# Low parts of q and k move from VectorE to GpSimd in an attention and two mixtures of experts

## The diff under test

The subtractions that make the low parts of q and k go from VectorE's queue to GpSimd's: four ahead of GpSimd's loop, and the one of step s+4 in iteration s, ahead of the packing of the sink weights of step s. The scale of the scores moves from the exponential to the evacuation of q, so that the maximum is reduced with a negated output and needs no operation after it; the masking value is fitted to that. Two clearings of `ks_hi` and `ks_lo` go.

```diff
+            def qk_lo(s):
+                half, par = s % 2, (s // 2) % 2
+                pool.wait_ge(qk_rounded, s + 1)
+                pool.tensor_tensor(qs_lo[:, s % 2, :, :], qT[:, s % 2, :, :], qs_hi[:, s % 2, :, :], ALU.subtract)
+                pool.tensor_tensor(ks_lo[:, 2 * half:2 * half + 2, par, :], kT[:, s % 2, :, :],
+                                   ks_hi[:, 2 * half:2 * half + 2, par, :], ALU.subtract).then_inc(qk_split, 1)
+
+            for s in range(4):
+                qk_lo(s)
             for s in range(STEPS):
+                if s + 4 < STEPS:
+                    qk_lo(s + 4)
                 if with_sinks(s):
                     pool.wait_ge(exp_done, s + 1)
...
-                act.activation(qT[:, c % 2, :, :], ps[:, 7, 0:256].rearrange("p (a n) -> p a n", a=2), ACT.Copy)
+                act.activation(qT[:, c % 2, :, :], ps[:, 7, 0:256].rearrange("p (a n) -> p a n", a=2), ACT.Copy,
+                               scale=SCALE)
...
-                                          bias=negmax[:, c % 2, l:l + 1], scale=SCALE,
+                                          bias=negmax[:, c % 2, l:l + 1],
...
-            dve.memset(ks_hi[:, :, 1, :].bitcast(f32), 0.0)
-            dve.memset(ks_lo[:, :, 1, :].bitcast(f32), 0.0)
...
-            def qk_lo(i, c):
-                half, par = c % 2, (c // 2) % 2
-                dve.wait_ge(qk_rounded, lin(i, 4, c + 1))
-                dve.tensor_tensor(qs_lo[:, c % 2, :, :], qT[:, c % 2, :, :], qs_hi[:, c % 2, :, :], ALU.subtract)
-                dve.tensor_tensor(ks_lo[:, 2 * half:2 * half + 2, par, :], kT[:, c % 2, :, :],
-                                  ks_hi[:, 2 * half:2 * half + 2, par, :], ALU.subtract).then_inc(qk_split, 1)
...
-                dve.tensor_reduce(maxs[:, par, :], sc[:, par, :, 0:columns(4 * i + c)], AX.X, ALU.max) \
-                   .then_inc(max_done, 1)
-                dve.wait_ge(max_done, lin(i, 4, c + 1))
-                dve.tensor_scalar(negmax[:, par, :], maxs[:, par, :], -SCALE, None, ALU.mult).then_inc(negmax_done, 1)
+                dve.tensor_reduce(negmax[:, par, :], sc[:, par, :, 0:columns(4 * i + c)], AX.X, ALU.max, negate=True) \
+                   .then_inc(negmax_done, 1)
...
             mask_max(0, 0)
-            qk_lo(0, 2)
             mask_max(0, 1)
-            qk_lo(0, 3)
...
                         mask_max(i, c + 2, between=lambda: sink_evacuate(i, c))
-                    if not final:
-                        qk_lo(i, c + 4)
                     if not (begin and c == 0):
                         x_evacuate(i, c - 1)
```

More of the change, by code:

```diff
@@ L16 @@
 MASKED = -8.0e9
+LOWEST = -1.0e9
 def attention_moe_moe(nc, q, k, v, n_sink, window, modality_id, w_gate1, modality_bias, w1a, w2a,
@@ L180, in attention_moe_moe @@
         negmax = take("negmax", [PART, 2, HH])
-        maxs = take("maxs", [PART, 2, HH])
         psums = take("psums", [PART, 4, HH])
@@ L286, in attention_moe_moe @@
         masked = sem("masked")
-        max_done = sem("max_done")
         negmax_done = sem("negmax_done")
@@ L1166, in _ @@
             link(dve.tensor_scalar(sinkcap[:, :, :], sink_iota[:, :, :], scal[:, 2:3], None, ALU.is_lt))
-            link(dve.tensor_scalar(sinkcap[:, :, :], sinkcap[:, :, :], KEEP - MASKED, MASKED, ALU.mult, ALU.add))
+            link(dve.tensor_scalar(sinkcap[:, :, :], sinkcap[:, :, :], KEEP - LOWEST, LOWEST, ALU.mult, ALU.add))
             def cap_near_sinks(par):
@@ L1170, in cap_near_sinks @@
                                               in1=okay[:, par, :], op0=ALU.is_lt, op1=ALU.max))
-                link(dve.tensor_scalar(cap[:, par, :], okj[:, par, :], KEEP - MASKED, MASKED, ALU.mult, ALU.add))
+                link(dve.tensor_scalar(cap[:, par, :], okj[:, par, :], KEEP - LOWEST, LOWEST, ALU.mult, ALU.add))
             cap_near_sinks(0)
-            qk_lo(0, 0)
-            qk_lo(0, 1)
             x_flat = x_rows[:, :, :].rearrange("p m n -> p (m n)")
@@ L1233, in _ @@
             last.then_inc(sinks_ready, 1)
-            link(dve.tensor_scalar(cap[:, 2:4, :], okay[:, :, :], KEEP - MASKED, MASKED, ALU.mult, ALU.add))
+            link(dve.tensor_scalar(cap[:, 2:4, :], okay[:, :, :], KEEP - LOWEST, LOWEST, ALU.mult, ALU.add))
             def split_sink_values():
```

## The computation

```python
def _attn_ref(q, k, v, n_sink, window):            # B, H, S, D = 2, 8, 768, 64
    scale = 1.0 / np.sqrt(D)
    scores = scale * np.matmul(q, k.transpose(0, 1, 3, 2))
    pos = np.arange(S)
    is_sink = pos[None, :] < int(n_sink)            # 4
    rel = pos[:, None] - pos[None, :]
    in_window = (rel >= 0) & (rel < int(window))    # 128
    scores = np.where(is_sink | in_window, scores, -1000000000.0)
    scores = scores - np.max(scores, axis=-1, keepdims=True)
    a = np.exp(scores)
    a = a / (np.sum(a, axis=-1, keepdims=True) + 1e-09)
    return np.matmul(a, v)

def reference(...):
    x = attention rows, (B * S, H * D)
    x = _moe_ref(x, ...)        # gate, one expert for each token
    return _moe2_ref(x, ...)    # all experts, mixed by normalised weights
```

## The kernel as it stood

| what | value |
|---|---|
| time, median of 3 runs | 1371.56 us (1371.56 to 1377.67) |
| the profiled execution's own time | 1373.39 us |
| its span | 1371.8 us |
| PE busy over the span | 1342.6 us (98%) |
| DVE, ACT, POOL busy over the span | 697.7, 446.3, 413.9 us |
| PE, DVE, ACT, POOL busy between 25 and 50 us | 22.64, 23.30, 22.15, 2.79 us |
| PE, DVE, ACT, POOL busy between 75 and 100 us | 23.75, 22.50, 23.00, 1.74 us |
| granted TensorE clock between 0 and 125 us | 1.00 |

### Its profile

One profiled execution on the slowest core, in us unless ns is written; L12 is line 12 of the kernel. 1 busy time (PEld: TensorE's weight loads), 2 busy tenths in 40 slices (PEclk: granted clock), 3 DMA queues, 4 the chain that ended last, 5 costly groups with the idle time before them and its releaser, 6 DMA issues.

```text
span 1371.8 us, 21258 instructions
## 1 busy us (share of the span) xinstructions
PE 1342.6 (98%) x7295; PEld 1193.1 (87%) x7296; DVE 697.7 (51%) x1296; ACT 446.3 (33%) x871; POOL 413.9 (30%) x596
## 2 busy tenths in 40 slices
PE   8999899999998999999999999999999999999997
PEld 7988588888887888888999998888999998888996
DVE  8885761333746454444445454444444454444443
ACT  6986342422433331222223131222223132212221
POOL 3100111114206451433416051433415051533431
PEclk9999999999999999999999999999999999999999
DMA  7440461130300111010101111010101111010111
GB/s 142 112 101 33 170 252 39 46 122 24 115 25 7 47 47 31 31 32 31 31 31 31 46 46 31 31 31 31 31 31 31 46 46 31 31 31 31 31 46 46
DMA packets 96942, 73.46 MB, mean 54 GB/s; under 512 B 45504, under 2 KB 78304, under 8 KB 96896
## 3 DMA queue, kind: packets, MB, share of 16 engines
q1 hardware_dynamic: 92560, 62.20, 14.9%
q0 software_dynamic: 3968, 10.65, 2.2%
q10 hardware_dynamic: 368, 0.02, 0.0%
HBM read 62.48 MB, written 10.23 MB: 53 GB/s over the span
## 4 chain that ended last, share of the span: by engine, by line
PE 70%; DVE 1%; POOL 1%; issue 0%; ACT 0%; POOLq 0%; DVEq 0%; ACTq 0%
PE ps L2183 37%; PE ps L2158 32%; PE ps L2103 0%; POOL w_lo L751 0%; PE ps L2089 0%; DVE h_lo L1609 0%; ACT w_hi L993 0%; DVE mix L1584 0%; DVE t_u L1621 0%; POOLq L58 0%; PE ps L2112 0%; DVE t_c L1635 0%; PE ps L2119 0%; POOL out_dram L820 0%; DVE t_u L1640 0%
## 5 line engine op out<-in xcount | busy, mean ns | idle before, releaser
L2158 PE MATMUL ps<-x_hi,w_hi 128*128 128x384 f32 x896 | 301.1, 336 | 2.9 <-DVE t_u L1621 1.6
L1651 DVE SCALAR_TENSOR_TENSOR acc<-ps,mix,acc 128x512 f32<-128x512 f32 x180 | 135.2, 751 | 329.1 <-PE ps L2183 329.1
L2183 PE MATMUL ps<-w_hi,h_hi 128*128 128x512 f32 x768 | 300.7, 392 | 0.0
L2183 PE MATMUL ps<-w_hi,h_lo 128*128 128x512 f32 x768 | 300.1, 391 | 0.0
L2183 PE MATMUL ps<-w_lo,h_hi 128*128 128x512 f32 x768 | 299.9, 390 | 0.0
L2158 PE MATMUL ps<-x_hi,w_lo 128*128 128x384 f32 x896 | 299.8, 335 | 0.0
L2158 PE MATMUL ps<-x_lo,w_hi 128*128 128x384 f32 x896 | 299.6, 334 | 0.0
L751 POOL TENSOR_TENSOR w_lo<-w_raw,w_hi 128x256 fp32r<-128x256 f32 x224 | 157.2, 737 | 89.0 <-ACT w_hi L993 89.0
L2183 PEld LDWEIGHTS ps<-w_hi,h_hi 128*128 128x128 f32 x768 | 144.6, 188 | 33.3 <-DVE h_lo L1609 5.3
L2158 PEld LDWEIGHTS ps<-x_hi,w_hi 128*128 128x128 f32 x896 | 168.2, 188 | 6.1 <-DVE t_u L1621 2.5
L2183 PEld LDWEIGHTS ps<-w_hi,h_lo 128*128 128x128 f32 x768 | 144.4, 188 | 30.6
(11 more groups left out here) (309 smaller groups left out, 1683.9 us busy)
## 6 DMA issues: line engine op xcount, KB each, us to landing
w_raw<-in_moe_w_dram SPq DMA_DIRECT2D x64, 256.0 KB, 2.9
w_raw<-in_moe_w_dram SPq DMA_DIRECT2D x16, 1024.0 KB, 5.0
first_raw<-in_moe_w_dram SPq DMA_DIRECT2D x4, 1024.0 KB, 8.2
stage_a<-in_moe_w_dram SPq DMA_DIRECT2D x4, 1024.0 KB, 5.0
stage_b<-in_moe_w_dram SPq DMA_DIRECT2D x4, 1024.0 KB, 8.0
y_rows_dram<-y_blk POOLq DMA_DIRECT2D x14, 256.0 KB, 2.4
q_raw<-in_q_dram SPq DMA_DIRECT2D x12, 256.0 KB, 3.2
k_raw<-in_k_dram SPq DMA_DIRECT2D x12, 256.0 KB, 4.2
```

Source lines behind the costliest of these rows:

```text
L1651: dve.scalar_tensor_tensor(out=acc[:, m, :], in0=ps[:, 4 + t % 3, :], scalar=mix_flat[:, bass.ds(e + m * (E + 1), 1)], in1=acc[:, m, :], o ...
L2158: last = pe.matmul(ps[:, bank, 0:CT], w_part[:, j, w, ks], x_part[:, x, k, cols], start=(opens and k == 0 and h == 0), stop=(k == 1 and h ...
L2183: last = pe.matmul(ps[:, 4 + t % 3, :], h_part[j][:, a, t // 3, ts], w_part[:, 2 * j + a, :], start=(j == 0 and a == 0 and n == 0), stop=( ...
```

## Measured

New time over old: 1.060, so slower.

The changed kernel takes 1453.81 us (median of 4 runs, 1451.41 to 1468.33) against 1372.19 us before: a ratio of 1.060, with a 95% interval of 1.057 to 1.063. The loss of about 82 us lies wholly in the attention: the last transpose of packed sink weights starts at 202.25 us where it started at 122.78 us, 79.5 us later, and the first transpose of the hidden rows of the routed experts, well behind the attention, at 256.2 where it was 176.5 us, 79.7 us later.

The account below looks back on a forecast made before the run. TensorE hardly rests in sink steps; GpSimd's queue order closes a longer loop through it. 1371.6 + 33 (loop) + 3 (late start) - 3 (shorter gaps) = about 1405 us, range 1389 to 1424 us.

Parts of the forecast that it names:

- The sign: Whole kernel: predicted slower with chance 0.93, same 0.03, faster 0.04.
- the loop: Low parts ahead of sink packing on GpSimd: step about 7.6 against 4.85 us, 33 us over twelve steps.
- the path that sets the loop's length: Sink transpose, copy, maximum, exponentials, evacuation, rounding: 5.6 us less 0.2; then subtractions 1.5 us and packing 0.65 us on GpSimd.
- the start: GpSimd, free of descriptors at 15.57 us, makes first low parts at about 17.0, not 10.7 us; 3 us stay.
- a TensorE clock that falls in the new gaps: TensorE in the gaps the change opens: named as what lies above the forecast; no size given.
- the relief: VectorE loses two 0.42 us subtractions and a 0.17 us negation per step; shorter gaps elsewhere give 3 us back.

Follow-up runs that it names:

- both repairs: Changed kernel with sink packing ahead of the low parts in GpSimd's queue and the first four low parts on VectorE: 1372.09 us, ratio 0.998.

## Afterwards

### Why the prediction was wrong

The sign and the loop were right; the path that sets the loop's length was not, nor was the size: 1405 us (1389 to 1424) was forecast, and 1453.8 us was measured.

**The cause of the outcome.** In GpSimd's queue the low parts of q and k of a step four ahead stand in front of the packing of the sink weights, and those low parts can't be made before ScalarE has rounded q and k, at the end of the step. TensorE waits for the packing, and so each of the twelve steps that do both waits for a chain over TensorE, ScalarE and GpSimd. With the packing put first, and nothing else changed, the kernel took 1387.6 instead of 1453.8 us, and the step fell from about 10 to 4.8 us. With that and the first four low parts back on VectorE it took 1372.1 us beside 1373.6 us for the kernel before. The move of these twenty pairs to GpSimd costs nothing in itself. The place in the queue, put right first, gave 66 us back, and the start, which stood late behind the DMAs that GpSimd issues first, the other 15.5 us.

**The loop, sized at the full clock.** The prediction put a step at "about 7.6 us against 4.85 us, 2.75 us more", in twelve steps, 33 us. With TensorE's waits filled with dummy transposes the clock stayed at 1.00 and the step was 7.69 us: the sum of rows was good, for that clock. TensorE waited for the packing in exactly twelve steps.

**The step that failed: the path of the loop, and with it the clock.** The prediction added the loop up over VectorE's maximum and ScalarE's exponentials, at the durations before, so that nothing in it grew with TensorE's clock. It named "a TensorE clock that falls in the new gaps" as what lies above its forecast, and left it out of the sum and, for its size, out of the range. The changed kernel's clock was 0.50 to 0.87 in the attention's stretches from 12.5 us on, where it was 1.00 before. A second path through the loop holds TensorE's own work in a row (values, scores, transposes of q and k): 4.13 us before, 7.23 us in a step at 0.50, which is 1.2 GHz. At the full clock it ends 0.37 us behind the exponentials, so that the prediction's sum came out; with the clock down it ends 3.24 us behind them and sets the step. So the step was 10.07 us on average, not 7.6 us. Dummy work in the waits of the start and of the twelve steps held the clock up and gave 33.4 us back (1453.8 to 1420.4 us). That the waits are what brings the clock down is shown by two runs: where the waits were filled, the clock stood at 1.00; and where only the start was undone, it was 1.00 just ahead of the first wait for the packing (37.5 to 40 us; the wait took 2.65 us) and 0.50 behind it (42.5 to 45 us). Of the 48.8 us by which the forecast missed, the other 15.4 us lie in the start and the relief, below, and in what the dummy work left; the runs do not part them further. The Trainium skill, "TensorE: Matmul & The Clock Gate", section "HAM oscillation — how this bites in real kernels", describes a kernel whose DMA waits throttle the clock in every iteration. This trace agrees that a wait in each step goes with a low clock, 0.60 between 50 and 100 us, but the twelve waits here are of 1.9 us on average, shorter than the DMA waits that the page gives for its kernel.

**The start.** The prediction had the first low parts at about 17.0 instead of 10.7 us and let 3 us of that remain, the lighter VectorE regaining half. The delay of the first scores was right (17.69 against 11.10 us). But the clock fell to 0.50 in that wait and once more in the steps after it: with the packing first, where only the late start is left, the kernel was 15.6 us slower than the one before, not 3. Even with the waits filled and the clock at 1.00, TensorE came to the first transpose of sink weights 5.5 us late (its dummy work ahead of it starts at 43.18 us, and before the transpose itself started at 37.65 us), so half was not regained.

**What VectorE's relief gives back.** The prediction counted 3 us. With all low parts back on VectorE and the rest of the change kept, the kernel took 1372.4 against 1372.0 us. With twenty of the twenty-four pairs of subtractions off VectorE and the queue in the better order it was 0.16% faster (interval 0.03 to 0.29%), about 2 us, where the runs of the kernel before lay between 1371.5 and 1377.6 us. TensorE sets the steps, as the prediction had read from the rows; VectorE had almost nothing to give back. The Trainium skill, "GPSIMD Engine Reference", section "4.1 Engine selection", advises VectorE for elementwise work, with GpSimd about twice as slow for two inputs. The trace has 0.72 against 0.42 us, a factor of 1.7, and the runs show that with the packing first this factor decided nothing: the order of the queue did.

**What stays open.** The costs do not add. The late start undone by itself gained nothing (1453.9 us; its four runs lay between 1441.4 and 1456.5 us), though it is worth 15.6 us once the loop is gone. In the profiled run the first transpose of sink weights came 12.1 us sooner, and then 11.6 us were lost between steps 11 and 16, the middle of the attention without sink weights, where the clock stayed at 0.50 and in the changed kernel had risen. What decides when the clock comes back in those steps was not tried.

### What to carry to other kernels

When work moves to an idle engine, look at its place in that engine's queue, not at its share of busy time: what another engine waits for must stand ahead of what can be made late, above all if the new work needs the last product of the same step. When a change opens waits of TensorE that recur in each step, work the loop out twice, with TensorE's rows at the full clock and at half of it, over each of its paths, and let the range reach the second: the path that holds TensorE's work can be about as long as the others at the full clock and much the longest at half. A first part at the start of a queue is late by all that stands before it there, and the wait can cost more through the clock than by its own length.

### What the runs showed of the hardware

The granted clock fell and stayed low under waits that leave TensorE busy, by the profile, most of the time: 19.55 of 25 us between 50 and 75 us in the changed kernel, at a mean clock of 0.60, with pauses of about 1.8 us once a step. A single, shorter pause also stood before a fall: in the kernel with both repairs the clock went from 1.00 to 0.50 (30.0 to 32.5 us) after a pause of 1.34 us and was back at 1.00 from 35 us on, while in the kernel with its waits filled the same pause of 1.34 us, up to 34.29 us, left it at 1.00. And it did not always come back at once under unbroken work: in the kernel with only its start undone, TensorE was busy, by the profile, for all of the 25 us from 125 to 150 us, and the granted clock stayed at 0.50, while in the kernel with the packing first it rose from 0.59 to 0.87 and 1.00 over three stretches of 12.5 us after the late start. What sets these apart was not tried. A slower clock also makes the same matmuls busy for longer (105 filled 19.55 us, 236 had filled 24.16 us), so that a busy share says little without the clock beside it.

GpSimd's work beside VectorE's, on the other hand, slowed neither where they met: with the packing first VectorE's maximum started at 62.73 us and took 1.22 us while GpSimd's subtraction, from 63.02 us, took 0.73 us; in the changed kernel, where the two ran apart, they took 1.22 and 0.72 us.
